# Ring expert tiles in halves, logits copied beside the exponential, 18 output buffers

### Which function is being tuned?

```python
# q, k, v: (4, 8, 576, 64); 2304 tokens, 512 channels
scores = where(block_i >= block_j, q @ k.T / 8, -1e9)        # blocks of 64
x = softmax(scores) @ v                                      # -> (2304, 512)
h = x @ w_in                                                 # 512 -> 2048
y = where(h >= 1, h, where(h <= -1, 0, (h + 1)**2 / 4)) @ w_out
logits = y @ phi                                             # (2304, 32): 8 experts x 4 slots
d = softmax(logits, axis=0)                                  # over the tokens
slot_input = (d.T @ y).reshape(8, 4, 512)
slot_out[e] = relu(slot_input[e] @ w1[e]) @ w2[e]            # w1: 512x1024, w2: 1024x512
out = softmax(logits, axis=1) @ slot_out                     # over the 32 slots
```

### Which lines change?

Four edits. w1 of experts 6 and 7 is loaded in four halves, each as soon as the ring slots below it have been used in the last unit, and no longer whole behind the last MLP step. The logits' fourth copy (rows 96 to 127 of the bank that holds the sum) is copied by VectorE right behind the maximum, while ScalarE takes the exponential of the other 96 rows; the transposes take all 128 rows. The reciprocal of the total scales a 96x32 selector ahead of the last slots, in place of slot_acc behind them. Each of the 18 output tiles has a buffer of its own, in tiles 8 and 9 and the start of tile 6, and goes out in one transfer each, 18 in place of 24.

```diff
-        NO = 6
-        o_sb = [place(f"o_sb{i}", [P, DM], F32, c_at + 2048 * i) for i in range(NO)]
+        o_sb = [place(f"o_sb{i}", [P, DM], F32, tile_at[8] + 2048 * i) for i in range(NT - 2)]
+        o_sb += [place(f"o_sb{i}", [P, DM], F32, c_at + 2048 * (i + 2 - NT)) for i in range(NT - 2, NT)]
...
         def rows_of(k):
             u, j = divmod(k, NJ)
-            tokens = []
-            for n in (2 * j, 2 * j + 1):
-                tokens.append(S * (2 * (u % 2) + n // 3) + 64 * (3 * (u // 2) + n % 3))
-            if tokens[1] == tokens[0] + 64:
-                return [(0, P, tokens[0])]
-            return [(64 * n, 64, tokens[n]) for n in range(2)]
+            b0, b1 = [NBLK * (2 * (u % 2) + n // 3) + 3 * (u // 2) + n % 3 for n in (2 * j, 2 * j + 1)]
+            return out.rearrange("(b r) n -> b r n", r=64)[b0:b1 + 1:b1 - b0]
...
-                    elif n < 8:
-                        sp.wait_ge(s_y, Y_USED(MLP_STEPS - 1))
...
+            def load_half(f):
+                n, half = divmod(f - STREAM[-N_RING], 2)
+                w = DC * EF // 2
+                sp.wait_ge(s_y, Y_USED(FF * last + f))
+                sp.dma_start(w1_sb[6 + n][:].rearrange("p c n -> p (c n)")[:, w * half:w * half + w],
+                             w1[6 + n].rearrange("(p c) n -> p (c n)", p=P)[:, w * half:w * half + w]
+                             ).then_inc(s_e[6 + n], 16)
...
+                if t - second_tick(FF * last) in [2 * f for f in STREAM[-N_RING:-1]]:
+                    load_half((t - second_tick(FF * last)) // 2)
...
-            for n in (6, 7):
-                load_expert(n)
             load_rest(9)
+            load_half(STREAM[-1])
             load_expert(EXPERTS + 2, 1)
...
-                for r0, rows, to in OUT_ROWS[k]:
-                    sp.dma_start(out[to:to + rows, :], o_sb[k % NO][r0:r0 + rows, :]).then_inc(s_out[k % NO], 16)
-            for i in range(NO):
-                sp.wait_ge(s_out[i], OUT_DONE(i + NO * ((NT - 1 - i) // NO)))
+                sp.dma_start(rows_of(k), o_sb[k][:]).then_inc(s_out, 16)
+            sp.wait_ge(s_out, 16 * NT)
...
             def side_turn_d(u):
                 pe.wait_ge(s_lg, u + 1)
+                pe.wait_ge(s_d, u + 1)
...
-                    mm = pe.transpose(bank[:, b, 64 * j:64 * j + 64], exp_all[0:64, P * j:P * j + P],
-                                      ident[0:64, 0:64])
+                    mm = pe.transpose(bank[:, b, P * j:P * j + P], exp_all[:, P * j:P * j + P], ident[:])
...
-                                pe.wait_ge(s_e[e], 16)
+                                pe.wait_ge(s_e[e], 32 if e >= 6 else 16)
...
             pe.wait_ge(s_slotin, 1)
+            pe.wait_ge(s_acc, UNITS)
-                mm = pe.matmul(bank[:, 6, SLOTS * c:SLOTS * c + SLOTS], slot_in[:, c:DM:DC], sel_sum[0:ROWS, 0, :],
+                mm = pe.matmul(bank[:, 6, SLOTS * c:SLOTS * c + SLOTS], slot_acc[:, c:DM:DC], sel_tot[0:ROWS, :],
                                start=True, stop=True)
...
-                act.activation(exp_all[:, :], bank[:, bank_of["sum", u], 0:U], ACT.Exp, bias=col(c_neg), scale=1.0,
-                               accum_out=col(c_sum)).then_inc(s_d, 1)
+                act.activation(exp_all[0:ROWS, :], bank[0:ROWS, bank_of["sum", u], 0:U], ACT.Exp,
+                               bias=small[0:ROWS, c_neg:c_neg + 1], scale=1.0,
+                               accum_out=small[0:ROWS, c_sum:c_sum + 1]).then_inc(s_d, 1)
...
-                if k >= NO:
-                    act.wait_ge(s_out[k % NO], OUT_DONE(k - NO))
-                act.activation(o_sb[k % NO][:], bank[:, k % 4, :], ACT.Copy).then_inc(s_oa, 1)
+                act.activation(o_sb[k][:], bank[:, k % 4, :], ACT.Copy).then_inc(s_oa, 1)
...
             def side_maximum(u):
                 dve.tensor_scalar(col(c_neg), col(new), -1.0, None, ALU.mult).then_inc(s_lmax, 1)
+                if u:
+                    dve.wait_ge(s_dturn, u)
+                dve.tensor_copy(exp_all[ROWS:P, :], bank[ROWS:P, bank_of["sum", u], 0:U]).then_inc(s_lg, 1)
...
             def side_total(u):
-                dve.tensor_copy(exp_all[SLOTS:2 * SLOTS, :],
-                                bank[SLOTS:2 * SLOTS, bank_of["sum", u], 0:U]).then_inc(s_lg, 1)
...
             dve.reciprocal(tot, tot).then_inc(s_tot, 1)
+            dve.wait_ge(s_tot, UNITS + 2)
+            dve.wait_ge(s_diag, DIAG_PICK)
+            dve.tensor_scalar(sel_tot[0:ROWS, :], sel_sum[0:ROWS, 0, :], small[0:ROWS, c_tot:c_tot + 1], None,
+                              ALU.mult).then_inc(s_slotin, 1)
             side_slots(last)
-
-            dve.wait_ge(s_tot, UNITS + 2)
-            dve.wait_ge(s_acc, UNITS)
-            dve.tensor_scalar(slot_in[:], slot_acc[:], small[0:ROWS, c_tot:c_tot + 1], None,
-                              ALU.mult).then_inc(s_slotin, 1)
...
-                if k >= NO:
-                    dve.wait_ge(s_out[k % NO], OUT_DONE(k - NO))
-                dve.tensor_copy(o_sb[k % NO][:], bank[:, k % 4, :]).then_inc(s_ov, 1)
+                dve.tensor_copy(o_sb[k][:], bank[:, k % 4, :]).then_inc(s_ov, 1)
```

More of the change, by code:

```diff
@@ L70, in build @@
         small = place("small", [P, 16])
+        sel_tot = place("sel_tot", [P, SLOTS])
         own = place("own", [P, 2, 2, MAX_NB])
@@ L147, in build @@
         so_r = place("so_r", [P, DM], F32R, YT_AT)
-        slot_in = place("slot_in", [ROWS, DM], F32, YT_AT + 2048)
         st_sb = place("st_sb", [P, DC, SLOTS], F32, YT_AT + 4096)
@@ L321, in build @@
         s_o, s_oa, s_ov = sem("s_o"), sem("s_oa"), sem("s_ov")
-        s_out = [sem(f"s_out{i}") for i in range(NO)]
+        s_out = sem("s_out")
         ZERO_SEL, ZERO_ALL = 3, 4
@@ L355, in build @@
         col = lambda n: small[:, n:n + 1]
+        row = lambda n: small[0:ROWS, n:n + 1]
         quarter = col(0)
@@ L376, in drained @@
             if kind == "sum":
-                return s_lg, where[0] + 1
+                return s_tot, where[0] + 1
             if kind == "turn_d":
@@ L384, in rows_of @@
             u, j = divmod(k, NJ)
-            tokens = []
-            for n in (2 * j, 2 * j + 1):
-                tokens.append(S * (2 * (u % 2) + n // 3) + 64 * (3 * (u // 2) + n % 3))
-            if tokens[1] == tokens[0] + 64:
-                return [(0, P, tokens[0])]
-            return [(64 * n, 64, tokens[n]) for n in range(2)]
-        OUT_ROWS = [rows_of(k) for k in range(NT)]
-        OUT_DONE = lambda k: 16 * sum(len(OUT_ROWS[n]) for n in range(k % NO, k + 1, NO))
-        TILE_ORDER = [0, 1, 2, 3, 4, 5, 8, 6, 7, 9]
+            b0, b1 = [NBLK * (2 * (u % 2) + n // 3) + 3 * (u // 2) + n % 3 for n in (2 * j, 2 * j + 1)]
+            return out.rearrange("(b r) n -> b r n", r=64)[b0:b1 + 1:b1 - b0]
+        assert STREAM[-N_RING:] == list(range(FF - N_RING, FF)) and len(STREAM) % N_RING == 0
         QUARTERS = [(GROUP, 0), (GROUP + 1, 0)]
@@ L489, in load_rest @@
             def load_rest(n):
+                assert n == 9
                 kind, e = order[n]
@@ L1035, in side_total @@
                     dve.wait_ge(s_alpha, u)
-                    dve.scalar_tensor_tensor(out=col(c_tot), in0=col(c_tot), scalar=col(c_alpha), in1=col(c_sum),
+                    dve.scalar_tensor_tensor(out=row(c_tot), in0=row(c_tot), scalar=row(c_alpha), in1=row(c_sum),
                                              op0=ALU.mult, op1=ALU.add).then_inc(s_tot, 1)
                 else:
-                    dve.tensor_copy(col(c_tot), col(c_sum)).then_inc(s_tot, 1)
-                dve.tensor_copy(exp_all[SLOTS:2 * SLOTS, :],
-                                bank[SLOTS:2 * SLOTS, bank_of["sum", u], 0:U]).then_inc(s_lg, 1)
+                    dve.tensor_copy(row(c_tot), row(c_sum)).then_inc(s_tot, 1)
             def side_turn_d(u):
-                v = bank[:, bank_of["turn_d", u], 0:64 * NJ].rearrange("p (j a s) -> p j a s", j=NJ, a=2)
+                v = bank[:, bank_of["turn_d", u], 0:P * NJ].rearrange("p (j a s) -> p j a s", j=NJ, s=SLOTS)
                 dve.wait_ge(s_dturn, u + 1)
@@ L1048, in side_turn_d @@
                 dve.tensor_copy(d_tok[:], v[:, :, 0, :]).then_inc(s_dtok, 1)
-                dve.tensor_copy(l_tok[:, NJ * u:NJ * u + NJ, :], v[:, :, 1, :]).then_inc(s_dtok, 1)
+                dve.tensor_copy(l_tok[:, NJ * u:NJ * u + NJ, :], v[:, :, ROWS // SLOTS, :]).then_inc(s_dtok, 1)
             def side_slots(u):
@@ L1096, in dve_program @@
             side_turn_d(last)
-            tot = small[:, c_tot:c_tot + 1]
+            tot = small[0:ROWS, c_tot:c_tot + 1]
             dve.wait_ge(s_tot, UNITS)
```

### What did one profiled run look like?

One profiled execution on the slowest core, in us unless ns is written; L12 is line 12 of the kernel. 1 busy time (PEld: TensorE's weight loads), 2 busy tenths in 40 slices (PEclk: granted clock), 3 DMA queues, 4 the chain that ended last, 5 costly groups with the idle time before them and its releaser, 6 DMA issues.

```text
span 672.6 us, 20164 instructions
## 1 busy us (share of the span) xinstructions
PE 609.5 (91%) x8154; PEld 487.2 (72%) x8154; DVE 440.5 (65%) x1264; ACT 275.9 (41%) x913; POOL 206.7 (31%) x433
## 2 busy tenths in 40 slices
PE   3468889899999999999999989999999999996974
PEld 2357777787888788787878778788788988972331
DVE  4648788778778787787676868777785434334223
ACT  5646644544544454433435433353432332220113
POOL 2769987764241332221221313222231000000000
PEclk9768989899999999999999999999999999996997
DMA  8584356685353592336572264652432799657958
GB/s 262 174 253 159 112 177 216 222 294 180 125 187 112 194 296 74 123 100 209 167 232 67 89 198 142 206 168 61 144 117 76 295 429 387 252 201 307 394 225 281
DMA packets 40909, 132.98 MB, mean 198 GB/s; under 512 B 5360, under 2 KB 11504, under 8 KB 39408
## 3 DMA queue, kind: packets, MB, share of 16 engines
q1 hardware_dynamic: 40816, 131.68, 57.2%
HBM read 118.55 MB, written 13.11 MB: 196 GB/s over the span
## 4 chain that ended last, share of the span: by engine, by line
PE 67%; DVE 11%; issue 5%; ACT 5%; DMA 4%; POOL 3%; SPq 1%; POOLq 0%; DVEq 0%; ACTq 0%
PE banks L652 9%; PE banks L630 8%; PE banks L653 8%; PE banks L654 8%; PE banks L632 8%; PE banks L631 8%; PE banks L606 7%; PE banks L586 5%; ACT prob L837 3%; DMA w_sb<-w 2%; PE banks L723 2%; DVE rest L961 2%; POOL prob L1172 2%; DVE own L943 2%; DVE g_full L993 1%
## 5 line engine op out<-in xcount | busy, mean ns | idle before, releaser
L1172 POOL TENSOR_SCALAR prob<-prob,inv 128x288 f32<-128x288 f32 (+8 forms) x288 | 133.6, 483 | 284.8 <-DVE inv L968 284.8
L630 PE MATMUL banks<-x_hi,w_hi 128*128 128x384 f32 x384 | 135.3, 352 | 3.1 <-issue 2.3
L632 PE MATMUL banks<-x_hi,w_lo 128*128 128x384 f32 x384 | 129.8, 338 | 0.0
L631 PE MATMUL banks<-x_lo,w_hi 128*128 128x384 f32 x384 | 129.5, 337 | 0.0
L837 ACT ACTIVATE prob<-banks,shift 128x288 f32<-128x288 f32 (+8 forms) x288 | 109.2, 400 | 46.9 <-DVE shift L952 39.0
L993 DVE SCALAR_TENSOR_TENSOR g_full<-g_a 128x384 f32<-128x384 f32 x96 | 57.9, 603 | 104.1 <-ACT g_a L859 103.7
L652 PE MATMUL banks<-w_hi,g_hi 128*128 128x512 f32 x288 | 118.7, 412 | 0.8 <-DVE y_tok L1009 0.6
L653 PE MATMUL banks<-w_lo,g_hi 128*128 128x512 f32 x288 | 114.6, 398 | 0.0
L654 PE MATMUL banks<-w_hi,g_lo 128*128 128x512 f32 x288 | 114.6, 398 | 0.0
L859 ACT ACTIVATE g_a<-banks,small 128x384 f32<-128x384 f32 x96 | 55.9, 583 | 141.7 <-PE banks L632 141.6
L606 PEld LDWEIGHTS banks<-prob_t,v_sb 64*64 64x64 f32 x3328 | 61.2, 141 | 37.4 <-issue 37.4
(11 more groups left out here) (96 smaller groups left out, 628.5 us busy)
## 6 DMA issues: line engine op xcount, KB each, us to landing
w_lo<-w_scr SPq DMA_DIRECT2D x40, 512.0 KB, 3.3
w_hi<-w_scr SPq DMA_DIRECT2D x40, 512.0 KB, 4.7
w_sb<-w SPq DMA_DIRECT2D x9, 2048.0 KB, 12.2
qk_sb<-qk SPq DMA_DIRECT2D x32, 384.0 KB, 5.4
w_sb<-w SPq DMA_DIRECT2D x21, 512.0 KB, 9.2
v_sb<-v SPq DMA_DIRECT2D x48, 192.0 KB, 4.2
v_sb<-v SPq DMA_DIRECT2D x32, 288.0 KB, 4.5
w_raw<-w_mlp SPq DMA_DIRECT2D x16, 512.0 KB, 4.9
```

The costliest lines, as they stand in the source:

```text
L630: pe.matmul(o, wh, xh, start=(c == 0), stop=False)
L631: pe.matmul(o, wh, xl, start=False, stop=False)
L632: mm = pe.matmul(o, wl, xh, start=False, stop=(c == DC - 1))
L1172: pool.tensor_scalar(v_, v_, inv[:, s, hd, n:n + 1], 1.0, ALU.mult, ALU.mult).then_inc(s_norm, 1)
```

### What were the times without the change?

| | before |
|---|---|
| time, median of 3 runs | 676.17 us (675.19 to 677.63) |
| the profiled execution's own time | 673.92 us |
| its span | 672.6 us |
| TensorE busy | 609.5 us, 91% |
| VectorE busy | 440.5 us, 65% |
| ScalarE busy | 275.9 us, 41% |
| moved by DMA | 132.98 MB, mean 198 GB/s |
| mean granted TensorE clock | 0.965 |

### What was predicted before the run?

Behind the last MLP step the prediction took a serial chain, then the transfers, as the bound. Logits to slots 1.6 us, w1 halves nothing and output 2.8 us make 4.4 us: 671.8 us, range 668.8 to 674.6.

### What happened to the run time?

The edit cost 2.8% of the run time.

| | before | after |
|---|---|---|
| time, median of 6 runs | 675.62 us (675.01 to 677.63) | 695.82 us (694.36 to 697.48) |
| the profiled execution's span | 672.6 us | 694.4 us |

The ratio is 1.0283, with a 95% interval from 1.0261 to 1.0305. The forecast was 671.8 us, with a range up to 674.6 us.

The account below looks back on a forecast made before the run.

Parts of the forecast that it names:

- Transfers would end 1.5 to 3.8 us sooner: Output stage: 4.72 MB at a full DMA share take 14.1 or 11.8 us; 2.8 us was taken as the gain.
- The rival of the prediction: Output: 2 KB-row writes already at the queues' limit, strided destinations slow them; only 1.6 us saved, 674.6 us; no own chance.
- the last term: Output stage: no more waits for buffers, transfers at a full DMA share; gain taken as 2.8 us.
- The logits' copy beside the exponential and the scaled selector: From logits to slots: transposes about 1.05 us sooner, slot_acc scaling off the chain for 0.55 us; sum 1.6 us.
- this gain is carried by the w2 transfers to the end of layer 2: Layers 1 and 2: w2 queue's start moves with layer 1, so the 1.6 us should reach the end of layer 2.
- Halves of w1 worth nothing: Ring's w1 tiles: halves move 3 MB into the MLP's last 8 us; layer 1 had no DMA wait, so no gain.
- Three things are changed in the stretch behind the last MLP step: Opening claim: the changes lie behind the last MLP step, where a serial chain, then transfers set the pace; together 4.4 us.

### Why was the prediction wrong?

The main cause: joining two far blocks of 64 rows into one transfer put six of the 18 output tiles on two of the 16 DMA engines each, and by the time it took the same two every time. With those six tiles sent as two transfers again, and all else of the change kept, the kernel took 670.57 us in place of 695.82; with them joined and nothing else changed, the kernel before went from 676.89 to 701.58 us. With three of the six joined it took 681.22 us (one run). The traces let the engines be counted, by packets of under 512 bytes, one for each engine of a transfer: the output stage has 384 of them, 24 x 16, when 24 transfers are sent, 204 with six tiles joined (12 x 16 + 6 x 2) and 294 with three joined (18 x 16 + 3 x 2).

The size follows from bytes. Two engines carry all of six tiles (6 x 128 KB each) and a sixteenth of the other twelve (12 x 16 KB), 960 KB or 983,040 bytes each. At the 25.6 GB/s an engine that the last stretch shows (51 GB/s at a share of 0.13, two of sixteen; 50 packets of 2 KB in 2 us) that is 38.4 us, and 41.75 us passed from the first output issue to the end, 3.35 us more. With three joined the same sum gives 25.0 us, and 28.15 us passed. Had the six run one behind the other on changing pairs, their own bytes would have taken 30.7 us and the other twelve would have passed beside them.

The Trainium skill states the rule in "DMA: Bandwidth & Descriptors", section "Why a DMA increments its semaphore by 16 and not by 1": a transfer uses the largest number of engines up to 16 that divides the slowest dimension above size one of both its access patterns. Here those are 2 blocks and 128 partitions, which gives 2, and the share of 0.13 and the 204 small packets agree.

Point by point:

- "Transfers would end 1.5 to 3.8 us sooner": this is the step that failed, twice. It divided the bytes of the output by the rate of all 16 engines, and so took for granted that 18 transfers share them as 24 did; the joined six ran on two. The rival of the prediction named strided destinations, but as a loss of the last term only (674.6 us): in it, too, the writes never got slower than before. The measured cost is 24.7 us in the kernel before and 25.25 us in the changed one.
- The same term was also wrong for the buffers alone, which were to give 2.8 us. With the old output stage put back the kernel took 671.28 us, and with 18 buffers and 24 transfers 670.57 us; from the first output issue to the end it was 16.98 and 16.66 us, and 16.33 us in the kernel before, so no gain of the buffers shows. The 1.5 to 3.8 us are 15.6 us less 14.1 and 11.8 us; the prediction doesn't say where the 15.6 us come from, nor how its range reaches down to 668.8 us, 2 us below what its largest terms give. The share of 0.83 at 278 GB/s was a mean over 17 us that included the start and the end. Cut finer, the DMA engines of the kernel before were busy 0.97 to 0.98 of the time in the middle, although its evacuating engines waited for buffers. Its busy time in steps of 4 us (granted clock, DMA share and GB/s last):

```profile
656.00:660.00 4.00, 2.92 (x9) 1.28 (x7) 2.16 (x4) 1.92 (x4) 0.00 (x0) 1.00 0.68 209
660.00:664.00 4.00, 2.37 (x5) 0.98 (x5) 1.78 (x3) 1.19 (x2) 0.00 (x0) 0.90 0.97 309
664.00:668.00 4.00, 2.15 (x3) 0.63 (x3) 1.70 (x3) 1.79 (x3) 0.00 (x0) 0.50 0.98 349
```

- The logits' copy beside the exponential and the scaled selector, forecast at 1.6 us: right, a little too large. From the last copy of the MLP's output (600.70 us before, 598.95 after) to the turned slots (614.50 and 611.38) the chain took 13.80 us before and 12.43 us after, 1.4 us less. Both savings came at their forecast size: the transposes begin 0.77 us behind the start of the exponential in place of 1.83, 1.06 us less against 1.05, and the scaling's place gives 0.54 us against 0.55. What was left out is that the transposes of 128 rows in place of 64 take 0.27 us longer.
- That this gain is carried by the w2 transfers to the end of layer 2: right. From the first w2 issue to the last copy of layer 2 it is 33.2 us before (618.55 to 651.72) and 32.7 us after (615.43 to 648.11).
- Halves of w1 worth nothing: not tested by itself. In the kernel after, layer 1 starts when the turned slots are copied and waits for no transfer, as before.
- Left out: "Three things are changed in the stretch behind the last MLP step". The logits' copy is changed in all six units. In the other five it stood on VectorE right ahead of the MLP's own elementwise work (before, in one unit, at 555.35 us for 0.55 us, with the MLP's next operation on VectorE at 555.93, though its input was ready at 555.72). From the 29th to the last of the MLP's 96 chunks VectorE's first operations stand 380.3 us apart before (214.87 to 595.14), and 378.5 us in the kernel after (214.87 to 593.39); the other three traces with the new logits step have 378.2, 378.2 and 377.8 us. Of the 1.8 us in the kernel after, 1.6 are there by the 77th chunk (506.2 and 504.7 us), while the first half of w1 is issued at 590.67 us. Of the four edits only the logits' copy acts that early, so the traces point to it; no run undid it alone. With the chain's 1.4 us this is 3.1 of the 3.6 us by which the kernel after comes earlier to its output. The kernel with the old output stage beat the one before by 5.6 us (interval 3.7 to 7.5); what lies above these 3.6 us is open.

### What carries over to other kernels?

Before two transfers are joined into one, look at the outermost dimension that the joined pattern gets: here two blocks outermost meant two engines, and six transfers in place of twelve cost 25 us. Where a low share raises the question how many engines a transfer used, count the small packets of its stage. When a DMA-bound stretch is priced, take share and rate from short windows in its middle; a mean with its edges in it promises room that is not there. A wait for a buffer is no room either, if the transfers that free it run at a share of 0.97.

### What did the hardware show that was not expected?

- A transfer of 256 KB to two blocks of 64 rows ran on two engines at about 51 GB/s together (204 packets of under 512 bytes in the stage, 12 x 16 + 6 x 2), and the six of them did not spread over different pairs, as far as time tells: it is that of all six on one pair (38.4 us of data, 41.75 us seen; with three joined 25.0 and 28.15).
- The joined transfers held up SyncE itself: single issues took up to 5.66 us with six joined, 2.96 us with three, and 0.63 us at most with the same buffers and the tiles apart. That the backlog on the two engines holds them is not shown directly.
- Writes of the output in 2 KB rows ran at 305 to 349 GB/s with a share of 0.93 to 0.98 (steps of 4 us, three traces with 24 transfers), less than the 371 GB/s of the w2 loads at 0.93; the 400 GB/s that the prediction took from those loads does not hold for these writes.
